# Placing the second product's tiles in three runs of two among the block products

**Trace summary.** One profiled execution on the slowest core, in us unless ns is written; L12 is line 12 of the kernel. 1 busy time (PEld: TensorE's weight loads), 2 busy tenths in 40 slices (PEclk: granted clock), 3 DMA queues, 4 the chain that ended last, 5 costly groups with the idle time before them and its releaser, 6 DMA issues.

```text
span 1984.8 us, 26249 instructions
## 1 busy us (share of the span) xinstructions
PE 1963.6 (99%) x10402; PEld 1762.8 (89%) x10402; DVE 790.9 (40%) x1379; ACT 809.6 (41%) x1394; POOL 1161.5 (59%) x868
## 2 busy tenths in 40 slices
PE   7999999999999999999999999999999999999999
PEld 7888888898888888889888889888888888888888
DVE  4656556554454332233423333233442333323333
ACT  4744444444433343334443333443443433333332
POOL 2666566565656655666555666556666556666553
PEclk9999999999999999999999999999999999999999
DMA  9522222222222222222232222222223222222221
GB/s 235 127 64 64 64 64 64 65 65 63 64 64 65 82 67 64 64 64 68 81 96 64 64 64 74 76 64 64 64 64 102 79 64 65 64 64 80 70 64 43
DMA packets 174985, 146.44 MB, mean 74 GB/s; under 512 B 9728, under 2 KB 141840, under 8 KB 174864
## 3 DMA queue, kind: packets, MB, share of 16 engines
q1 hardware_dynamic: 174144, 144.74, 24.9%
q10 hardware_dynamic: 720, 0.03, 0.0%
HBM read 140.01 MB, written 4.72 MB: 73 GB/s over the span
## 4 chain that ended last, share of the span: by engine, by line
PE 97%; DMA 1%; DVE 1%; ACT 0%; issue 0%; SPq 0%
PE ps L1107 17%; PE ps L1106 17%; PE ps L1105 16%; PE ps L1077 15%; PE ps L1075 15%; PE ps L1078 15%; DMA qkv<-in_v 1%; PE ps L983 1%; PE ps L966 1%; PE ps L1113 0%; PE ps L997 0%; PE ps L1124 0%; SPq L361 0%; PE ps L951 0%; DVE acc L922 0%
## 5 line engine op out<-in xcount | busy, mean ns | idle before, releaser
L463 POOL TENSOR_TENSOR w1l<-raw,w1h 128x768 fp32r<-128x768 f32 x120 | 223.0, 1859 | 735.1 <-PE ps L1078 734.3
L1107 PE MATMUL ps<-w2h,hh 128*128 128x512 f32 x1440 | 571.9, 397 | 0.0
L1106 PE MATMUL ps<-w2l,hh 128*128 128x512 f32 x1440 | 569.2, 395 | 0.0
L1075 PE MATMUL ps<-ring_parts,w1h 128*128 128x384 f32 x1680 | 563.7, 336 | 3.5 <-DVE hh L781 2.8
L1078 PE MATMUL ps<-ring_parts,w1l 128*128 128x384 f32 x1680 | 562.0, 335 | 0.0
L1105 PE MATMUL ps<-w2h,hh 128*128 128x512 f32 x1440 | 561.1, 390 | 0.0
L602 ACT ACTIVATE hh<-ps 128x384 fp32r<-128x384 f32 x240 | 118.2, 492 | 614.9 <-DVE ps L793 493.3
L1075 PEld LDWEIGHTS ps<-ring_parts,w1h 128*128 128x128 f32 x1680 | 315.8, 188 | 35.5 <-issue 5.0
L1077 PE MATMUL ps<-x_parts,w1h 128*128 128x384 f32 x960 | 323.1, 337 | 0.0
L1107 PEld LDWEIGHTS ps<-w2h,hh 128*128 128x128 f32 x1440 | 270.1, 188 | 57.4
L1078 PEld LDWEIGHTS ps<-ring_parts,w1l 128*128 128x128 f32 x1680 | 315.5, 188 | 0.0
(11 more groups left out here) (106 smaller groups left out, 1769.6 us busy)
## 6 DMA issues: line engine op xcount, KB each, us to landing
raw<-in_moe_w SPq DMA_DIRECT2D x384, 256.0 KB, 3.4
raw<-in_moe_w_in SPq DMA_DIRECT2D x48, 256.0 KB, 3.8
raw<-in_moe_w_out SPq DMA_DIRECT2D x48, 256.0 KB, 3.0
qkv<-in_q SPq DMA_DIRECT2D x16, 288.0 KB, 10.1
qkv<-in_k SPq DMA_DIRECT2D x16, 288.0 KB, 9.5
qkv<-in_v SPq DMA_DIRECT2D x16, 288.0 KB, 11.5
out<-acc SPq DMA_DIRECT2D x12, 192.0 KB, 2.5
out<-acc SPq DMA_DIRECT2D x12, 128.0 KB, 2.4
```

What stands on the lines that cost most here:

```text
L463: nc.gpsimd.tensor_tensor(w1l[:, u % 2, B22:T1, :].rearrange("p m c -> p (m c)"), r[:, KW:4 * KW], w1h[:, u % 2, B22:T1, :].rearrange("p m ...
L1075: nc.tensor.matmul(bank, wh, xh, start=i in (M1, M2, M5) and kt == 0, stop=False, skip_group_check=True)
L1106: nc.tensor.matmul(ps[:, t, :], hi, wl, start=False, stop=False)
L1107: last = nc.tensor.matmul(ps[:, t, :], lo, wh, start=False, stop=closes_sum(u) and i == 1)
```

**Starting point.**

| what | before |
|---|---|
| median time (lowest to highest) | 1981.89 us (1981.74 to 1983.35) |
| profiled execution, span | 1984.8 us |
| TensorE busy | 1963.6 us, 99% |
| TensorE weight load busy | 1762.8 us, 89% |
| VectorE, ScalarE busy | 790.9 us, 809.6 us (40%, 41%) |
| GpSimd busy | 1161.5 us, 59% |
| chain that ended last | PE 97%, DMA 1%, DVE 1% |
| granted TensorE clock, 80 to 1900 us | 1.00 of 2.4 GHz |

**Reference program.**

```python
# q, k, v: (4, 8, 576, 64); x: 2304 rows of 512; all float32
kv = einsum('bhsd,bhse->bhde', k, v); out = einsum('bhsd,bhde->bhse', q, kv)
x = out / rms(out) * g_norm                    # to (2304, 512)
h = x @ w_in                                   # (512, 2048)
x = (max(h, 0) + alpha * min(h, 0)) @ w_out    # (2048, 512)
P = exp(x @ w_gate - max)                      # (2304, 8), then 8 rounds of normalizing rows and columns
out = sum over e of P[:, e] * (max(x @ w1[e], 0) @ w2[e])   # 8 experts, F = 1024
```

**Change tried.** Tile `i - 1` of the second product stood behind block product `i`, for `i` from 1 to 6. Now tiles 0 and 1 stand behind the second block product (`i` = 1, M2), tiles 2 and 3 behind the fourth (`i` = 3, M5), and tiles 4 and 5 behind the seventh (`i` = 6, M4). What the tiles compute and what they wait for is as before.

```diff
@@ -348,6 +348,8 @@
         def logits_bank(g):
             return TB * g + TB - 1
 
+        SECONDS_BEHIND = {1: (0, 1), 3: (2, 3), 6: (4, 5)}
+
         GATE_UNIT = MLP_UNITS + 2
@@ -1155,8 +1157,9 @@
                         product(u, i)
                     behind(u, i)
                     gates(u, i)
-                    if u >= 1 and i >= 1:
-                        second(u - 1, i - 1)
+                    if u >= 1:
+                        for t in SECONDS_BEHIND.get(i, ()):
+                            second(u - 1, t)
                     at = turn_at(u, i)
                     if at:
                         turn_x2(*at)
```

**Outcome.** Change in run time: +0.78%.

| | before | after |
|---|---|---|
| median time | 1982.09 us (1981.74 to 1983.35, 4 runs) | 1998.63 us (1996.94 to 2000.31, 4 runs) |
| profiled execution's own time, and its span | span 1984.8 us | 1999.57 us, span 1997.8 us |
| TensorE busy | 1963.6 us | 1971.5 us |
| VectorE, ScalarE, GpSimd busy | 790.9, 809.6, 1161.5 us | 787.9, 797.0, 1157.6 us |

The ratio is 1.0078 (95% interval 1.0066 to 1.009): slower by 0.8%. The kernel before was measured again beside the experiments: 1984.05 us (1982.47 to 1987.03, 7 runs) beside the first four, 1983.51 us (1981.57 to 1984.94, 10 runs) beside the last two, and the ratios given there are to these.

What follows compares the result with a forecast made beforehand. The prediction took the tensor engine as the bound, with no matmul removed and no gain at seams; tile 0's delay of 0.2 us, 119 times, adds 24 us to 1982 us, giving 2005 us, range 1994 to 2016 us.

Steps and rivals of the forecast that it cites:

- TensorE is the bound and the runs of two save nothing at the seams: Tensor engine: matmuls start without a gap, every 0.17 or 0.23 us; seams cost nothing, so fewer save nothing.
- M7 ends 1.39 us later, GpSimd's three instructions follow it, and the slack at tile 0 is 1.28 us: M7 to GpSimd's L463, L467, L474 to next unit's tile 0: GpSimd ends 0.11 us after the load should begin.
- Each unit loses 0.17 to 0.28 us, 24 us in all: Tile 0: wake-up of 0.05 to 0.15 us plus a 0.19 us load in the open; 119 times 0.2 us.
- All units are alike, so the delay counts 119 times: M7 follows tile 0 and GpSimd follows M7, so the delay returns in every unit: 119 times 0.2 us.
- M4's wait for VectorE's sum behind M7 becomes tight but stays hidden: At M4: cover falls from a product and a tile to one product, hidden in the same delay beside GpSimd's path.
- The waits of the third and fourth tile keep room: Second product's third and fourth tile: their waits were claimed to keep room; no size given.
- The other side, that GpSimd's chain is done earlier than recorded and tile 0 never waits: Chain L463 to L474 done 0.2 us sooner than recorded; time stays 1982 us; chance of within 0.2% was 0.10.

Runs made afterwards that it cites:

- the first four: GpSimd released by M5, 2084.72 us; old places in units 26 to 32, 1991.06; no tile moved, release by tile 3, 2001.15; M5 release plus old places, 2073.15.
- the last two: Changed kernel with GpSimd released by tile 3 instead of M7, 1992.60 us; the same with old tile places in units 26 to 32, 1989.11 us.

**Why the prediction came true, and where its sum did not.**

The kernel went from 1982.1 to 1998.6 us. The main cause is that the new order takes away cover from waits that the old one hid. In the ordinary units tile 0 of the second product waits for GpSimd (85 of them lost 5.8 us, 4.9 of it so), and in the units that normalize the gates TensorE waits for VectorE (8.2 us). With the tiles in pairs and GpSimd alone released 1.0 us earlier, 82 of the 85 ordinary units were back at 15.64 us and the time was 1992.6 us; with the tiles alone put back in the seven gate units the stretch around them took 167.6 us (167.5 before, 175.7 with the change), and the time was 1991.1 us.

- *TensorE is the bound and the runs of two save nothing at the seams.* Right. With GpSimd's wait gone, a unit with three runs of two took 15.64 us, as one with six single tiles. Single starts moved (a first product took 1066 ns instead of 1044, a second tile 1372 instead of 1389), and the sum stayed.
- *M7 ends 1.39 us later, GpSimd's three instructions follow it, and the slack at tile 0 is 1.28 us.* Right. Tile 0's weight load began at 1013.48 us instead of 1013.35, 0.05 us after GpSimd's end. With no tile moved and only GpSimd released 1.4 us later, a unit took 15.76 us, against 15.64.
- *Each unit loses 0.17 to 0.28 us, 24 us in all.* This is the term that was mis-sized. It set the whole record of a weight load, 0.19 us, behind the wait. In the trace the next load begins 0.11 us after the late one, at 1013.59 us, and if the matmul entered then, it was 0.07 us late, not 0.2; the one behind it came 0.07 us late too. The median ordinary unit lost 0.06 us. The Trainium skill, "TensorE: Matmul & The Clock Gate", section "LDWEIGHTS (loading the stationary operand)", gives a load the number of its columns divided by 1.2, in ns, an estimate of 0.107 us for 128; by that, the trace's 0.11 us agrees, and the record's 0.188 us holds more than the part that a matmul waits for.
- *All units are alike, so the delay counts 119 times.* This was taken for granted, and missed 8.2 us, about half of the measured loss. In the units that normalize the gates a small matmul stands behind M4, the last block product, and needs VectorE's split that follows M3, the one ahead of it. One tile and one product covered that (2.43 us), now one product does (1.04 us), and five such places lost 0.8 to 1.1 us each. Behind M6, the third block product, the fourth (M5) now follows the small matmul at once and waits for VectorE to read its result, where a tile had stood between: 0.5 us more at three places and 0.7 at one, against 0.6 us less at a fifth, where the old order too had let TensorE wait. The fourth tile waits for another split in three of these units, 0.2 us each. In the unit after them 1.2 us more went: VectorE's six scalings of `acc` ran beside GpSimd's instructions and took 7.55 us instead of 5.02. With GpSimd released 1.0 us earlier that unit was back at 16.45 us (16.31 before, 17.49 with the change).
- *M4's wait for VectorE's sum behind M7 becomes tight but stays hidden.* Right for 82 of the 85 ordinary units, where 0.23 us of room is left, and wrong for three: there VectorE starts the sum 0.35 us later than elsewhere, in the kernel before as well, and with the cover gone each lost 0.3 us, 0.9 us in all, whatever GpSimd did. The cover was also misread: two tiles and a product stood there before (3.8 us), not one tile and a product, and M4 had 3.0 us of room.
- *The waits of the third and fourth tile keep room.* Right in the ordinary units; in three gate units the fourth tile lost the 0.2 us named above.
- *The other side, that GpSimd's chain is done earlier than recorded and tile 0 never waits.* It did not happen; the wake-up came 0.05 us after the recorded end.

That the predicted 2005 us and the measured 1998.6 us are near each other is in part luck: one term was three times too large, and a loss of 8.2 us was left out.

Two things stay open. Why VectorE starts one sum 0.35 us late in the same three units of six kernels is not shown. And no kernel has both losses undone and nothing else: with GpSimd released one tile earlier and the tiles put back in the gate units the time was 1989.1 us, as in these units that release fell late and made VectorE wait for GpSimd (5.3 us).

**What to carry to other kernels.**

Before moving work in a loop whose bound is one engine, list for each wait of that engine what stands between the producer's start and the wait, and take the smallest slack: here 1.28 us against a move of 1.39. Then do the same for the few turns that hold extra work, because they had the least cover. A wait that keeps 0.2 us of room in the usual turn can still show in a few turns where its producer starts late. A wait that seems only to guard a buffer may also keep two engines apart: before loosening it, look at what the other engine does at the new time.

**What the runs showed of the hardware.**

- Some of VectorE's instructions whose inputs all lie in SBUF wait for a GpSimd instruction that runs beside them, often to its end; the row sum just ahead of the one shown below kept its 0.30 us. A 128x768 subtraction of two SBUF tensors took 0.95 us free and 3.0 us (mean of 20) with GpSimd's turn moved onto it, 128x144 took 0.31 and 2.13 us, and even a 128x18 one of a single SBUF input took 1.92 us instead of 0.17, done at 532.30 us with GpSimd's at 532.27. The split with a PSUM bank among its inputs kept 0.56 us everywhere. These are the two rows of that short one, in VectorE's and in GpSimd's timeline after:

```profile
530.38 1.92 DVE L838 TENSOR_SCALAR rsum<-rsum 128x18 f32<-128x18 f32 x1
```

```profile
529.80 2.47 POOL L476 TENSOR_TENSOR w2l<-raw,w2h 128x1024 fp32r<-128x1024 f32 x1
```

  The Trainium skill, "SBUF — State Buffer", section "Who interferes with whom", says that VectorE's second pair of ports is also GpSimd's only one, and that whichever engine issues first holds it for its whole instruction. The traces agree: the rows shown of held instructions end 0.03 to 0.8 us after the GpSimd instruction beside them, and the splits that read one SBUF tensor beside PSUM kept their 0.56 us.
- The other way round it may be the same: GpSimd's low part of the plain blocks, 1.85 us as a rule, took 2.07 us where it began at 1304.40 us, during VectorE's split `hh<-c,hh` (1304.19 to 1304.75 us); this is argued from the starts, and no run isolated it.
- Behind a weight load that came late the next load began 0.11 us after its start, though the record of the late one is 0.19 us long, in two kernels alike (1013.48 to 1013.59 and 1028.51 to 1028.62 us).
- VectorE started its sum 0.09 us after the end of the product that it waits for in 82 of 85 units, and 0.45 us after it in the other three, the same three in six kernels (715.53, 1022.50 and 724.33 us are the starts of three such sums, late, usual and late).
